# Eighteen weight slots and gather-first order in the second mixture; odd heads' v on GpSimd's queue in the attention

## What was changed

In the attention the v of the odd heads is loaded by GpSimd's queue, a load ahead of each store of x1; ScalarE's three small loads come later, and an exponential of one column is called first; the first weight pieces are prepared two tiles sooner. In the second mixture `wh` and `wl` have 18 slots instead of 16 (in the first mixture the two spare ones hold the next mixture's gate weights, which are loaded sooner); GpSimd gathers the rows of tile g+2 at the start of step g instead of those of g+3 behind the scatter; VectorE scales tile g-1 ahead of splitting the rows of g+2, and TensorE transposes those rows between the halves of the second product. In both mixtures TensorE waits for each piece of weights instead of for four, and the second tile's split rows have buffers of their own, so that they are transposed and split between the halves of the first tile's product.

```diff
@@ -45,11 +45,12 @@
     EARLY = PX
-    LAG = 16
+    LAG = 14
     SKIP = 4096
+    SLOTS = 2 * PX + 2
     SCALE = float(DH) ** -0.5
     assert S % CHUNK == 0 and N % (2 * P) == 0 and D == BANK and DH == CHUNK and F == 2 * BANK
-    assert SKIP > N
+    assert SKIP > N and E * D == 4 * PIECE and E * PX % SLOTS + 8 == SLOTS
...
@@ -303,6 +312,12 @@
+        def split_rows(j):
+
+            if isinstance(j, int) and j == 1:
+                return [second_rows[:, n, :].rearrange("p (c t) -> p c t", c=DC) for n in range(2)]
+            return xTh[:, :, :], xTl[:, :, :]
+
         def stand_alone(eng):
@@ -320,6 +335,12 @@
             return sum(len(spans(i)) for i in range(j % QS, j + 1, QS))
+
+        def heads_v(t, half, par):
+
+            b, c = divmod(t * 2 + half, CPB)
+            src = v[b].rearrange("(g e) s d -> g e s d", e=2)[:, par, c * CHUNK:(c + 1) * CHUNK, :]
+            return vin[par * CHUNK:(par + 1) * CHUNK, t % VS, half, :, 0:DH], src.rearrange("g r d -> r g d")
@@ -373,11 +394,7 @@
                 for half in range(2):
-                    b, c = divmod(t * 2 + half, CPB)
-                    for par in range(2):
-                        src = v[b].rearrange("(g e) s d -> g e s d", e=2)[:, par, c * CHUNK:(c + 1) * CHUNK, :]
-                        sp.dma_start(vin[par * CHUNK:(par + 1) * CHUNK, u, half, :, 0:DH],
-                                     src.rearrange("g r d -> r g d")).then_inc(v_in[u], 16)
+                    sp.dma_start(*heads_v(t, half, 0)).then_inc(v_in[u], 16)
@@ -456,24 +473,30 @@
             x1_tiles = x1.rearrange("(t p) d -> t p d", p=P)
-            def low_parts(c, slot):
+            def low_parts(c, slot, m=0):
...
                 if isinstance(c, int):
-                    w = c % (2 * PX)
+                    w = c % (2 * PX) if m == 0 else (c - E * PX) % SLOTS
                     src, high, low = ring[:, slot], wh[:, w], wl[:, w]
                 else:
-                    one = bass.ds(c % (2 * PX), 1)
+                    one = bass.ds(c % (2 * PX) if m == 0 else (c + 8) % SLOTS, 1)
                     src, high, low = ring[:, bass.ds(slot, 1), :], wh[:, one, :], wl[:, one, :]
...
+            def load_odd(t):
+                for half in range(2):
+                    pool.dma_start(*heads_v(t, half, 1)).then_inc(v_odd_in[t % VS], 16)
+
+            for t in range(VS):
+                load_odd(t)
             for t in range(NT):
                 pool.wait_ge(x_here, t + 1)
+                if t + VS < NT:
+                    load_odd(t + VS)
                 pool.dma_start(x1_tiles[t], xrow[:, t % XS].rearrange("p g e d -> p (g e d)")).then_inc(x_out[t % XS], 16)
...
                     low_parts(t - LAG, (t - LAG) % RING)
-            for c in range(NT - LAG, FIRST):
-                low_parts(c, c % RING)
...
@@ -568,18 +591,20 @@
-                def step(g, ahead=True, first=False):
+                def step(g, ahead=True, first=False, m=m):
...
                     lo, middle, hi = due(m, g)
+                    if m == 1 and reached(g, 1) and ahead:
+                        gather(g + 2)
                     if first:
                         scatter(g - 2)
-                    split(lo, middle)
+                    split(m, lo, middle)
                     if reached(g, 2) and not first:
                         scatter(g - 2)
-                    if ahead:
+                    if m == 0 and ahead:
                         gather(g + 3)
-                    split(middle, hi)
+                    split(m, middle, hi)
@@ -597,7 +622,7 @@
                     step(g)
-                step(total - 3, ahead=False)
+                step(total - 3, ahead=(m == 1))
                 step(total - 2, ahead=False, first=True)
@@ -607,10 +632,8 @@
         def _(act):
-            act.wait_ge(k_in[0], 16)
-            act.dma_start(wgate1[:, :, 0:E], wg1.rearrange("(c p) e -> p c e", p=P)).then_inc(s_w, 16)
-            act.dma_start(wgate1[:, :, E:2 * E], wog1.rearrange("(c p) e -> p c e", p=P)).then_inc(s_w, 16)
-            act.dma_start(cap_i[:, :], cap.partition_broadcast(P)).then_inc(s_w, 16)
+            act.wait_ge(s_const, 1)
+            nc.scalar.activation(gate[:, 0:1], zeros[:, 0:1], ACT.Exp)
@@ -642,6 +665,10 @@
                     last.then_inc(even_here, 1)
+                if t == -2:
+                    act.dma_start(wgate1[:, :, 0:E], wg1.rearrange("(c p) e -> p c e", p=P)).then_inc(s_w, 16)
+                    act.dma_start(wgate1[:, :, E:2 * E], wog1.rearrange("(c p) e -> p c e", p=P)).then_inc(s_w, 16)
+                    act.dma_start(cap_i[:, :], cap.partition_broadcast(P)).then_inc(s_w, 16)
                 if 0 <= t < NT - 1:
@@ -654,20 +681,29 @@
-            def round_expert(m, e, used, between=None):
+            def round_expert(m, e, used, between=None, earlier=None):
...
                         between()
-                    if i == 0:
+                    if i == 0 and earlier is None:
                         act.wait_ge(h1_done[mixture], last)
-                    if i == PW:
+                    if i == PW and earlier is None:
+                        act.wait_ge(y_done[mixture], last)
+                    if i == 0 and earlier is not None and not isinstance(e, int):
+                        act.wait_ge(y_done[mixture], earlier)
+                    if i == SLOTS - 2 * PX and earlier is not None:
+                        act.wait_ge(h1_done[mixture], last)
+                    if i == PW + SLOTS - 2 * PX and earlier is not None:
                         act.wait_ge(y_done[mixture], last)
                     act.wait_ge(piece_in[i % RING], e * (16 * PX // RING) + 16 * (i // RING + 1 + PX // RING * E * m))
-                    dst = wh[:, e * PX + i] if isinstance(e, int) else (
-                        wh[:, bass.ds((e % 2) * PX + i, 1), :].rearrange("p a f -> p (a f)"))
+                    if isinstance(e, int):
+                        dst = wh[:, (e * PX + i) % SLOTS]
+                    else:
+                        one = bass.ds((e % 2) * PX + i if m == 0 else (e * PX + i) % SLOTS, 1)
+                        dst = wh[:, one, :].rearrange("p a f -> p (a f)")
                     nc.scalar.copy(dst, ring[:, i % RING]).then_inc(wh_here, 1)
@@ -677,6 +713,13 @@
+            act.wait_ge(lg_done, NT)
+            for u in range(XS):
+                act.wait_ge(x_out[u], 16 * (NT // XS))
+            for half in range(2):
+                act.dma_start(gate_rows(half), wg2[half * E // 2:(half + 1) * E // 2].rearrange("e d -> (e d)").unsqueeze(0)
+                              .partition_broadcast(P)).then_inc(wg2_in, 16)
+            act.dma_start(wgate2[:, :, :], wg2_cols.rearrange("(c p) e -> p c e", p=P)).then_inc(wg2_in, 16)
             exponentials(0)
...
@@ -710,8 +747,9 @@
             act.wait_ge(routed, 2)
-            with act.Fori(2, E) as e:
-                round_expert(1, e, (1, last_tile(act, e - 2, 1)))
+            round_expert(1, 2, (1, last_tile(act, 0, 1)), earlier=0)
+            with act.Fori(3, E) as e:
+                round_expert(1, e, (1, last_tile(act, e - 2, 1)), earlier=last_tile(act, e - 3, 1))
...
@@ -907,12 +945,13 @@
                     rows = ps_xT[:, :].rearrange("p (c t) -> p c t", c=DC)
+                    high, low = split_rows(j)
                     dve.wait_ge(xT_done[m], j + 1)
-                    if reached(j, 1):
+                    if reached(j, 2):
                         dve.wait_ge(h1_done[m], j)
-                    nc.vector.tensor_copy(xTh[:, :, :], rows).then_inc(xTh_here[m], 1)
+                    nc.vector.tensor_copy(high, rows).then_inc(xTh_here[m], 1)
                     dve.wait_ge(xTh_here[m], j + 1)
-                    nc.vector.tensor_tensor(xTl[:, :, :], rows, xTh[:, :, :].bitcast(F32), ALU.subtract).then_inc(xT_here[m], 1)
+                    nc.vector.tensor_tensor(low, rows, high.bitcast(F32), ALU.subtract).then_inc(xT_here[m], 1)
...
@@ -1001,8 +1040,8 @@
                         relu(0, 0)
+                        x_split(1)
                         relu(0, 1)
-                        x_split(1)
                         if m == 0:
@@ -1054,14 +1093,17 @@
                         return
+                    if m == 1 and reached(g, 1):
+                        scaled(g - 1)
                     next_rows(g + 3)
                     x_split(g + 2)
+                    if m == 1:
+                        return
                     if reached(g, 1):
-                        if m == 0:
-                            next_logits(g - 1, range(E // 2, E))
+                        next_logits(g - 1, range(E // 2, E))
                         scaled(g - 1)
                     elif m == 0:
-                        dve.wait_ge(wg2_in, 32)
+                        dve.wait_ge(wg2_in, 48)
@@ -1120,7 +1162,8 @@
                     pe.wait_ge(pT_here, t + 1)
-                    pe.wait_ge(v_in[t % VS], 64 * (t // VS + 1))
```

(64 more changed lines are left out.)

## The program it belongs to

```python
scores = scale * np.matmul(q_c, k_c.transpose(0, 1, 2, 4, 3))
attn = softmax(scores); out = np.matmul(attn, v_c)      # x: (2304, 512)

# mixture 1
for e in range(E):
    mask = e_idx == e                                    # argmax of x @ w_gate
    h = np.maximum(x[mask] @ w1[e], 0.0)
    out[mask] = gate_w[mask, None] * eom[mask, e, None] * (h @ w2[e])
# mixture 2, the same on the result of mixture 1, at most `capacity` = 576 rows an expert
h = np.maximum(np.einsum('ecd,edf->ecf', disp, w1), 0.0)
y = np.einsum('ecf,efd->ecd', h, w2)
out[i] = gate_w[i] * y[expert_idx[i], pos[i]]
```

## Where the time went without the edit

| | before |
|---|---|
| time, median of 3 (us) | 663.73 |
| time of the profiled execution (us) | 665.01 |
| its span (us) | 663.2 |
| TensorE busy (us) | 619.5 (93%) |
| VectorE busy (us) | 440.2 (66%) |
| GpSimd busy (us) | 404.7 (61%) |
| ScalarE busy (us) | 187.4 (28%) |
| mean granted TensorE clock | 0.956 |

### Profiler output for the unedited kernel

How to read it: one execution, slowest core, us unless ns; L and a number is a source line. 1 busy time by engine, 2 the same in 40 slices (tenths; PEclk the granted TensorE clock), 3 DMA queues, 4 the chain that set the end, 5 groups by cost and what they waited for, 6 DMA issues and landing times.

```text
span 663.2 us, 15074 instructions
## 1 busy us (share of the span) xinstructions
PE 619.5 (93%) x4226; PEld 499.5 (75%) x4227; DVE 440.2 (66%) x1005; ACT 187.4 (28%) x241; POOL 404.7 (61%) x274
## 2 busy tenths in 40 slices
PE   6998949999999999999999799999999999999595
PEld 5776735788888888888888577888888888888484
DVE  4998857568979999978999654444543454543242
ACT  3776742222231222224323102022024300223320
POOL 1110163995697539798996218573576772469964
PEclk8999975999999999999999869999999999999898
DMA  9999784797466235566564214442444542246631
GB/s 207 235 248 233 199 257 114 257 330 278 162 215 218 95 115 191 164 221 214 195 219 156 69 34 159 160 141 68 164 130 154 198 136 94 65 152 218 211 122 41
DMA packets 81999, 113.35 MB, mean 171 GB/s; under 512 B 30553, under 2 KB 48985, under 8 KB 81840
## 3 DMA queue, kind: packets, MB, share of 16 engines
q1 hardware_dynamic: 67616, 86.00, 42.9%
q0 software_dynamic: 7840, 24.64, 10.9%
q10 hardware_dynamic: 6512, 2.30, 1.3%
HBM read 94.05 MB, written 20.08 MB: 172 GB/s over the span
## 4 chain that ended last, share of the span: by engine, by line
PE 72%; issue 6%; DMA 6%; POOL 5%; DVE 5%; ACT 3%; POOLq 1%; ACTq 0%; DVEq 0%; SPq 0%
PE b L1207 18%; PE b L1208 17%; PE b L1209 17%; POOL wl L468 5%; PE b L1229 4%; DMA ring<-in_moe_w 3%; PE b L1202 2%; PE b L1111 2%; PE b L1089 2%; PE b L1152 2%; PE b L1099 2%; DMA out<-y,sidx 1%; DMA x<-y,sidx 1%; PE b L1131 1%; ACT wh L671 1%
## 5 line engine op out<-in xcount | busy, mean ns | idle before, releaser
L468 POOL TENSOR_TENSOR wl<-ring,wh (+1 forms) x128 | 303.1, 2400 | 25.0 <-ACT wh L671 20.8
L671 ACT CAST wh<-ring 128x1024 f32 (+1 forms) x112 | 113.3, 1049 | 376.5 <-PE b L1209 242.0
L1207 PE MATMUL b<-wh,hTh 128*128 x328 | 132.9, 405 | 3.3 <-POOL wl L468 3.3
L1207 PE MATMUL b<-wh,xTh 128*128 x320 | 130.0, 406 | 1.8 <-issue 1.8
L1209 PE MATMUL b<-wl,hTh 128*128 x328 | 129.1, 394 | 0.0
L1208 PE MATMUL b<-wh,hTl 128*128 x328 | 128.7, 393 | 0.0
L1208 PE MATMUL b<-wh,xTl 128*128 x320 | 127.5, 398 | 0.0
L1209 PE MATMUL b<-wl,xTh 128*128 x320 | 126.0, 394 | 0.0
L994 DVE SCALAR_TENSOR_TENSOR unread<-b,gates,wg_rows 128x512 f32<-128x512 f32 x144 | 99.3, 745 | 0.0
L900 DVE TENSOR_SCALAR h<-b 128x512 f32<-128x512 f32 x80 | 55.3, 695 | 58.2 <-PE b L1209 57.8
L924 DVE CAST hTh<-b 128x512 fp32r<-128x512 f32 x80 | 51.5, 684 | 42.0 <-PE b L1229 40.0
(11 more groups left out here) (178 smaller groups left out, 655.5 us busy)
## 6 DMA issues: line engine op xcount, KB each, us to landing
ring<-in_moe_w SPq DMA_DIRECT2D x128, 512.0 KB, 3.4
vin<-in_v SPq DMA_DIRECT2D x72, 64.0 KB, 4.2
x<-xrow POOLq DMA_DIRECT2D x18, 256.0 KB, 4.6
out<-zeros SPq DMA_DIRECT2D x18, 256.0 KB, 3.8
qin<-in_q SPq DMA_DIRECT2D x6, 512.0 KB, 6.3
kin<-in_k SPq DMA_DIRECT2D x6, 512.0 KB, 6.1
wg_rows<-in_moe_w_gate ACTq DMA_DIRECT2D x1, 2048.0 KB, 7.1
qin<-in_q SPq DMA_DIRECT2D x2, 384.0 KB, 5.3
```

The costliest lines, as they stand in the source:

```text
L468: nc.gpsimd.tensor_tensor(low, src, high.bitcast(F32), ALU.subtract).then_inc(wl_here, 1)
L671: nc.scalar.copy(dst, ring[:, i % RING]).then_inc(wh_here, 1)
L1207: nc.tensor.matmul(dst, high, weights(wh, *wt), start=start, stop=False)
```

## On the chip

Slower: a run takes 4.4% more time than it did.

The change made the kernel slower: 693.4 us (median of 4, 692.8 to 695.4) against 664.3 us (median of 4, 663.4 to 665.5) for the kernel before in the same comparison. The ratio is 1.044, with a 95% interval of 1.041 to 1.047. The forecast was 653 us.

What follows compares the result with a forecast made beforehand. TensorE bounds mixture 2 except near the end, where it waits for GpSimd's low parts; VectorE is over 95% busy in the attention. Sum: 663.7 - 3 (attention) - 1.5 (heads) - 6 (end of mixture 2) = 653 us, range 646 to 660.

Steps and rivals of the forecast that it cites:

- The gather ahead of the pieces does no harm: Mixture 2, GpSimd: the gather stands ahead of the pieces, one step later; rows still needed only mid following second product; unpriced.
- End of mixture 2: 6 us back, by two more slots and waits by piece: Mixture 2's end: two pieces (4.7 us) made early, products begun under their last pieces (about 2 us a stall); 6 us back.
- Two heads: 1.5 us: Start of both mixtures: TensorE's 0.88 us wait for the second tile's rows goes, given their own buffers; 1.5 us for two.
- Attention: 3 us faster: Attention: first scores about 2 us sooner, and maybe another 1 us from halving SyncE's v load issues; 3 us in all.
- The early start: Start of attention: with three DMA issues and a 1.28 us table load out of ScalarE's way, first scores about 2 us sooner.
- halving SyncE's issues takes off another 1 us: Attention: SyncE's queue needed 4.27 us for one tile's four v loads; halving that may take off another 1 us.
- the way to the other side: Attention: GpSimd's v loads issue slowly, compete with x1 stores, cost 0.6 us a tile, some 10 us: 664 to 666; slower 0.07.

## Looking back

### Why the prediction was wrong

**Main cause: VectorE's order in mixture 2.** The change makes VectorE write y of tile g-1 ahead of splitting the rows of tile g+2. y has one buffer, and VectorE may write it only when the scatter of the tile before has landed; GpSimd issues that scatter behind weight pieces of 2.4 us each, and it takes some 4 us to land. So the split, which TensorE needs next, stood behind a DMA that it has nothing to do with. TensorE waited 30.1 us in ten waits, and ran at 1.2 GHz for a while behind them. With these lines alone put back the kernel took 663.0 us instead of 693.4. This is the step that failed: the prediction put the reordering at nothing, without a reason. It followed TensorE's and GpSimd's queues in mixture 2 and not VectorE's, which is busy for less than half of the time there (120 of 273 us). But VectorE waited 57.2 us for scatters in the kernel before. That wait stood last in its step, behind the split of the next rows, and until 600 us TensorE lost nothing by it.

**"The gather ahead of the pieces does no harm."** Right: with VectorE's order back, gather first and gather last took 663.0 and 663.4 us. With y first the old order was even slower, 706.7 us in one execution. What the prediction left out is what the same change did to VectorE's order.

**"End of mixture 2: 6 us back, by two more slots and waits by piece."** The sign was right, hidden under the loss, and 6 us is the upper end of what the profiles show. With VectorE's order back mixture 2 took 266.8 to 268.0 us in three profiles. With mixture 2 as before the change it took 273.3 us in one profile and 271.0 us in another (the kernel before with only the load of v moved), so the gain was 3 to 6.5 us, with part of it from the head of the mixture. The wait was misread: TensorE's longest stop near the end was not for low parts but 6.1 us for gathered rows, whose gather stood behind eight weight pieces of 18.9 us together in GpSimd's queue.

```profile
602.20 18.91 POOL L468 TENSOR_TENSOR wl<-ring,wh  x8
622.60 1.02 POOL L559 DMA_INDIRECT xg<-x,gidx  x1 [0.31 <-issue]
626.25 1.11 PE L1202 MATMUL b<-ident,xg 128*128 128x128 f32 x4 [6.13 <-DMA xg<-x,gidx]
```

The waits for low parts were 3.3 us. With VectorE's order back, the gather and the low parts took 4.1 and 1.5 us; with the gather back in its old place as well, the wait for the gather was gone and that for low parts was 8.1 us. No run takes the slots, the waits by piece and the turn between the halves apart.

**"Two heads: 1.5 us."** The gap of 0.88 us behind the first hidden turn became 0.35 us in both mixtures of the changed kernel, so the two heads gave about 1.1 us. Mixture 1, where no loss lies on top, took 276.9 and 277.0 us in the two profiles without this part of the change, and 274.8 to 275.9 us in the six with it. That is 1.0 to 2.2 us, some of it from the waits by piece, against the 0.8 us of one head.

**"Attention: 3 us faster."** The first gathered tile was transposed 2.3 us later, at 115.3 us instead of 113.0 us, and at 114.3 to 118.9 us in the profiles of the four kernels with this attention. The early start was real: the first scores were computed at 9.60 us instead of 12.30 us, the ScalarE table load having moved to 0.85 us. The step that failed here was that halving SyncE's issues takes off another 1 us. The 4.27 us for one tile's four v loads was the longest of the first nine tiles; the others took 2.6 to 3.7 us, in a tile of 4.0 us. And from 12 to 90 us TensorE waited for no load at all in the kernel before, so faster issues had nothing to give back.

The prediction named this load as the way to the other side, but for a wrong reason and at a price too high. GpSimd's issues took 0.62 us each in the median, as SyncE's did. With this load alone moved, the kernel before took 668.3 us, 5.5 us more and not some 10. The loss was not spread over the tiles at 0.6 us each either. The loads and stores did land later (q after 8.2 instead of 6.3 us, x1 after 6.7 instead of 4.6 us), but TensorE waited only 0.85 us for one. It lost 5.9 us in two tiles, by one stop of 2.90 us that the profile puts down to nothing and by a granted clock of 0.72 instead of 1.00 around and behind it. With SyncE loading all of v, the changed kernel transposed its first gathered tile at 111.8 us, and at 109.8 us with VectorE's order put back too, so that 1 to 3 us of the forecast 3 were there without the move. Why TensorE stops when the load is moved is not shown.

The Trainium skill ("DMA: Bandwidth & Descriptors", section "SWDGE vs HWDGE vs iDMA") says that GpSimd's and the hardware queues feed different internal queues of a DMA engine, which takes turns between them. By that rule v on a queue of its own gets a turn beside q and k. The trace agrees as far as it goes: with this load alone moved, GpSimd's queue went from 16.5% to 29.0% of the engines' time, and q, k and x1 all landed later. It doesn't show that the turns cause TensorE's stops.

**Together:** with VectorE's order and the load of v put back and everything else kept, the kernel took 655.9 us, 7 us less than the kernel before beside it, where the forecast was 10.5 us. So the parts that were priced are a real gain and about two thirds of the forecast. The two orders put back cost over 35 us together: VectorE's 30 us, which the sum left out, and the load of v 5 us, which it counted as a gain of 1 us.

### What to carry to other kernels

Before moving an instruction forward in an engine's queue, list what it waits for and who stands behind it; an engine that is half idle can still be the critical one, if its idle time is a wait for a DMA at the end of a step. A wait of tens of microseconds in the profile that costs nothing is a warning about what may be put behind it. Before moving a load to another queue, look whether any engine waits for that load. Here none did, the DMA engines were almost full, and the move cost 5.5 us.

### What the runs showed of the hardware

TensorE stopped for 2 to 4 us in the middle of a group of equal matmuls, between which the program has no wait. The timeline of TensorE in the changed kernel:

```profile
41.02 0.31 PE L1188 MATMUL b<-ident,xrow 128*128 128x128 f32 x1
43.62 0.80 PE L1188 MATMUL b<-ident,xrow 128*128 128x128 f32 x3 [2.29 <-issue]
```

In the three other kernels with the changed attention and this load on GpSimd's queue (VectorE's order, GpSimd's order, or both put back), TensorE stopped at the same place, between the first and the second of the same four transposes, for 3.39, 2.56 and 3.67 us. In the two with v back on SyncE's queue this stop was gone. The DMA queues of the changed kernel from 41.0 to 41.5 us show a packet of instructions at just that time (packets, MB, share):

```profile
q1 hardware_dynamic: 258, 0.11, 96.5%
q8 instruction: 1, 0.02, 15.5%
```

The packet took 1.2 us (15.5% of 16 engines for 0.5 us), about half of the stop. The stop in the middle of another group, between the 25th and the 26th of 32 small matmuls, was 1.75 to 2.40 us in the four profiles with half of v on GpSimd's queue, and 0.38 and 3.14 us in the two with all of v on SyncE's. All such idle time of TensorE for which the profile names no cause, from 12 to 90 us, was 6.5 to 8.7 us in those four and 2.4 and 3.3 us in those two. In the kernel before it was 3.5 us, and 4.6 us with the load of v alone moved. So such stops are longer with GpSimd's load but don't need it. That they are waits for instruction packets in a crowded DMA is argued from place and time; no run isolates it.

The Trainium skill ("Runtime: NRT & Kernel Launch", section "Instruction fetch mechanics") says that a sequencer fetches its instructions in blocks of 16 KiB by a DMA queue of its own, at a cost that is mostly hidden. The size agrees, with 12 packets and 0.20 MB on that queue from 12 to 94 us in the changed kernel; if the stops are such fetches, the cost wasn't hidden in this attention.
